# Attention followed by two gated feed-forward layers: another order of the first loads, splits and ScalarE steps, and sixteen filler matmuls on TensorE

## The diff under test

The q and k data of a unit are laid out pair by pair, so that one half of the bytes is enough for half of the pairs; unit 0 is loaded as two transfers with a wait for each. The q and k transfer of unit 1 goes ahead of the first two weight chunks, and other early transfers change places. Chunks 0, 1 and 2 are rounded by VectorE between its attention steps where ScalarE did it ahead of unit 0. Later ScalarE splits of chunks below 8 go ahead of an eviction. TensorE gets eight matmuls behind the scores of unit 1, and four each behind the transposes of steps 2 and 3; their result in PSUM bank 7 is not read.

```diff
@@ -27,7 +27,8 @@
 NC = 2
 TQ = NC * QB
 NU = B * S // TQ
-UQ, UK = NP * NC * QB, NP * NC * KEYS
+PQ, PK = NC * QB, NC * KEYS
+UQK = NP * (PQ + PK)
 N_T = QB // CHUNK
 N_M = NC * N_T
 N_VAR = 3
@@ -101,7 +102,6 @@
     return 6 + RING_AT["f", f] % 2 if f < F_LAST else (f - F_LAST) % 4
 
 
-SPLIT_FIRST = (0, 1, 2)
 SPLIT_AT = {4: 3, 5: 4, 6: 4, 7: 5, 8: 6, 9: 6, 10: 7, 11: 7, 12: 8, 13: 8, 14: 9, 15: 10, 16: 11}
 RAW_SLOT = [j % 3 if j < C_O else j % 2 for j in range(N_CHUNK)]
 RAW_PREV = [max([k for k in range(j) if RAW_SLOT[k] == RAW_SLOT[j]], default=None) for j in range(N_CHUNK)]
@@ -111,8 +111,8 @@
 def load_order():
 
 
-    first = [("qk", 0), ("chunk", 0), ("chunk", 1), ("qk", 1), ("chunk", 2), ("v", 0), ("chunk", 3),
-             ("qk", 2), ("v", 1), ("chunk", 4), ("qk", 3), ("chunk", 5)]
+    first = [("qk", 0), ("qk", 1), ("chunk", 0), ("chunk", 1), ("v", 0), ("chunk", 2), ("qk", 2), ("chunk", 3),
+             ("v", 1), ("qk", 3), ("chunk", 4), ("chunk", 5)]
     events = []
     for p in range(NU):
         events.append((p - QK_RING + 0.3, ("qk", p)))
@@ -167,7 +167,7 @@
 
 
         R_VL = R_B + 24 * KB
-        qk_sb = at("qk_sb", R_VL, [P, QK_RING, UQ + UK], F32)
+        qk_sb = at("qk_sb", R_VL, [P, QK_RING, UQK], F32)
         v_sb = at("v_sb", R_VL + 10 * KB, [P, V_RING, NC, H, D], F32)
         mask_b = at("mask_b", R_VL + 18 * KB, [P, MQ + MK], BF16)
         a_sb = at("a_sb", R_U, [P, A_RING, 2, NP, KEYS], F32)
@@ -278,6 +278,7 @@
         ident_ok = sem("ident_ok")
         edge_ok = sem("edge_ok")
         qk_in = [sem(f"qk_in{i}") for i in range(QK_RING)]
+        qk_first = sem("qk_first")
         v_in = [sem(f"v_in{i}") for i in range(V_RING)]
         raw_in = [sem(f"raw_in{i}") for i in range(3)]
         w_hi = sem("w_hi")
@@ -368,7 +369,11 @@
                 if p >= QK_RING:
 
                     sp.wait_ge(scored, p - QK_RING + 1)
-                sp.dma_start(qk_sb[:, p % QK_RING, :], qk[p, :, :]).then_inc(qk_in[p % QK_RING], 16)
+                c0 = 0
+                if p == 0:
+                    c0 = UQK // 2
+                    sp.dma_start(qk_sb[:, 0, 0:c0], qk[0, :, 0:c0]).then_inc(qk_first, 16)
+                sp.dma_start(qk_sb[:, p % QK_RING, c0:], qk[p, :, c0:]).then_inc(qk_in[p % QK_RING], 16)
 
             def load_v(p):
                 if p >= V_RING:
@@ -461,7 +466,10 @@
                     pe.wait_ge(mask_ok, 2)
                 if n >= 2:
                     pe.wait_ge(exped, 2 * NP * (n - 1))
-                pe.wait_ge(qk_in[s], 16 * (n // QK_RING + 1))
+                if n == 0:
+                    pe.wait_ge(qk_first, 16)
+                else:
+                    pe.wait_ge(qk_in[s], 16 * (n // QK_RING + 1))
                 i = n % ST
                 mk = MQ + KEYS * (0 if i == 0 else 2 if i == ST - 1 else 1)
                 for e in range(2):
@@ -472,10 +480,13 @@
                         mask_b[rows, mk:mk + KEYS].rearrange("p (j k) -> p j k", j=1).broadcast_to([D, NP, KEYS]),
                         start=True, stop=False)
                 for p in range(NP):
+                    if n == 0 and p == NP // 2:
+                        pe.wait_ge(qk_in[0], 16)
                     for c in range(NC):
                         for e in range(2):
                             rows = slice(D * e, D * e + D)
-                            at_q, at_k = (p * NC + c) * QB, UQ + (p * NC + c) * KEYS
+                            at_q = p * (PQ + PK) + c * QB
+                            at_k = p * (PQ + PK) + PQ + c * KEYS
                             last = nc.tensor.matmul(
                                 psum[QB * c:QB * c + QB, bank + e, p * KEYS:(p + 1) * KEYS],
                                 qk_sb[rows, s, at_q:at_q + QB], qk_sb[rows, s, at_k:at_k + KEYS],
@@ -513,16 +524,25 @@
                                 start=True, stop=True)
                 last.then_inc(attended, 1)
 
+            def keep_busy(times):
+
+                for _ in range(times):
+                    nc.tensor.matmul(psum[:, 7, 0:MQ + MK], mask_b[:, 0:MQ], mask_b[:, :], start=True, stop=True)
+
             for i in range(ATTN_STEPS):
                 u, v = f_slots(i)
                 if i < NU:
                     scores(i)
+                if i == 1:
+                    keep_busy(8)
                 if i == 3:
                     attend(0)
                 if u is not None:
                     f_tile(u)
                 if i >= 2:
                     transposes(i - 2)
+                if i == 2 or i == 3:
+                    keep_busy(4)
                 if v is not None:
                     f_tile(v)
                 if i >= 3:
@@ -657,12 +677,16 @@
                 take_max(i)
                 if i >= 1:
                     invert_sum(i - 1)
+                if i <= 1:
+                    split_hi(dve, i)
                 if i == 1:
-                    split_hi(dve, 3)
+                    split_hi(dve, 2)
                 if i == 3:
                     x_parts(0)
                 if i >= 2:
                     copy_transposed(i - 2)
+                if i == 2:
+                    split_hi(dve, 3)
             invert_sum(NU - 1)
             x_parts(9)
             copy_transposed(10)
@@ -823,18 +847,18 @@
             act.wait_ge(half_ok, 1)
             nc.scalar.activation(exp_warm[:, :], half_neg[:, :], ACT.Exp)
 
-            split_hi(act, 0)
-            split_hi(act, 1)
-            split_hi(act, 2)
             for i in range(NU):
                 u = f_slots(i)[0]
                 before = f_slots(i - 1)[1]
+                for j in SPLIT_AT:
+                    if SPLIT_AT[j] == i and j < C_SG:
+                        split_hi(act, j)
                 if before is not None:
                     evict(before)
                 if i >= 4:
                     copy_x(i - 3)
                 for j in SPLIT_AT:
-                    if SPLIT_AT[j] == i:
+                    if SPLIT_AT[j] == i and j >= C_SG:
                         split_hi(act, j)
                 set_bias(i)
                 exps(i, 0)
@@ -858,8 +882,8 @@
             evict(F_AT["u", 2, 0])
             gelu_v(3)
             evict(F_AT["v", 10])
+            copy_x(11)
             vn_hi_part(1)
-            copy_x(11)
             gelu_v(4)
             evict(F_AT["u", 2, 1])
             vn_hi_part(2)
@@ -996,12 +1020,12 @@
                 nc.gpsimd.tensor_tensor(rstd[:, i:i + 1], var_e[:, i:i + 1], half_neg[:, :],
                                         ALU.pow).then_inc(rstd_ok, 1)
 
-            for j in SPLIT_FIRST:
-                split_lo(pool, j)
+            split_lo(pool, 0)
+            split_lo(pool, 1)
             for i in range(NU):
                 normalise_rows(i)
-                if i == 0:
-                    split_lo(pool, 3)
+                if i <= 1:
+                    split_lo(pool, i + 2)
                 for j in SPLIT_AT:
                     if SPLIT_AT[j] == i + 1:
                         split_lo(pool, j)
@@ -1078,7 +1102,8 @@
 
     q_t = q.reshape(B, NP, 2, ST, NC, QB, D).transpose(0, 3, 2, 6, 1, 4, 5)
     k_t = windows(mem_k, k).reshape(B, NP, 2, ST, NC, KEYS, D).transpose(0, 3, 2, 6, 1, 4, 5)
-    qk = np.concatenate([q_t.reshape(NU, P, UQ), k_t.reshape(NU, P, UK)], axis=-1)
+    qk = np.concatenate([q_t.reshape(NU, P, NP, PQ), k_t.reshape(NU, P, NP, PK)], axis=-1)
+    qk = qk.reshape(NU, P, UQK)
     v_win = windows(mem_v, v).reshape(B, NP, 2, ST, NC, KEYS, D).transpose(0, 3, 5, 4, 1, 2, 6)
     return {
         "qk": c(qk),
```

## The program it belongs to

```python
# attention: q, k, v are (2, 8, 768, 64); chunks of 32 queries see 8 memory keys and a window of 56 keys
for c in range(24):
    k_full = concat([mem_k, k[:, :, l_start:r_end]]); v_full = concat([mem_v, v[:, :, l_start:r_end]])
    a = exp(scores - max(scores)); a = a / (sum(a) + 1e-09)      # scores = q_c @ k_full.T / 8
    out[:, :, chunk] = a @ v_full
# first layer: x is (2, 768, 512)
h = gelu_tanh(x @ w_in); u, v = h[..., :512], h[..., 512:]
v_n = (v - mean(v)) / sqrt(var(v) + 1e-06) * g_ln
x = x + (u * (einsum('ts,bsd->btd', w_sg, v_n) + b_sg)) @ w_out
# second layer
h = relu(x @ w_in2)
return (h * sigmoid(conv3_over_sequence(h)) @ w_out2)
```

## Where the time went without the edit

| what | value |
|---|---|
| median time of 3 runs | 346.78 us (346.77 to 347.94) |
| profiled execution, own time | 349.77 us |
| profiled execution, span | 348.0 us |
| TensorE busy | 331.5 us, 95% |
| VectorE, ScalarE, GpSimd busy | 50%, 46%, 34% |
| share of TensorE in the chain that ended last | 87% |

### Its profile

One profiled execution on the slowest core, in us unless ns is written; L12 is line 12 of the kernel. 1 busy time (PEld: TensorE's weight loads), 2 busy tenths in 40 slices (PEclk: granted clock), 3 DMA queues, 4 the chain that ended last, 5 costly groups with the idle time before them and its releaser, 6 DMA issues.

```text
span 348.0 us, 6235 instructions
## 1 busy us (share of the span) xinstructions
PE 331.5 (95%) x2508; PEld 301.3 (87%) x2508; DVE 174.6 (50%) x254; ACT 160.8 (46%) x429; POOL 117.8 (34%) x130
## 2 busy tenths in 40 slices
PE   5489799999999899999999999999999999999997
PEld 4367588888787799999999999999999988888886
DVE  2163244444446856997444433699999982000000
ACT  3774747776563864400002222788898762110101
POOL 3551615553422988875337876000000000000000
PEclk9558989999999999999999999999999999999999
DMA  7965736551111100121001322111200001101111
GB/s 254 277 217 171 227 89 214 195 193 49 47 49 44 65 2 0 30 62 30 3 0 30 81 72 62 30 30 32 60 33 1 0 2 60 60 32 60 43 48 63
DMA packets 10749, 26.26 MB, mean 75 GB/s; under 512 B 1496, under 2 KB 1760, under 8 KB 10720
## 3 DMA queue, kind: packets, MB, share of 16 engines
q1 hardware_dynamic: 10712, 25.85, 23.9%
q10 hardware_dynamic: 8, 0.01, 0.0%
HBM read 22.70 MB, written 3.15 MB: 74 GB/s over the span
## 4 chain that ended last, share of the span: by engine, by line
PE 87%; issue 4%; POOL 4%; DMA 3%; DVE 1%; ACT 0%; SPq 0%; POOLq 0%
PE psum L414 80%; PE psum L510 3%; DMA qk_sb<-qk 2%; PE psum L479 2%; POOL a_sb L983 2%; PE psum L496 2%; POOL wu_r L361 1%; DMA raw<-weights 1%; PE psum L469 1%; POOL wv_r L361 0%; DVE negmax L607 0%; DVE x_r L630 0%; DVE x_r L632 0%; ACT wv_r L350 0%; DVE bn L645 0%
## 5 line engine op out<-in xcount | busy, mean ns | idle before, releaser
L414 PE MATMUL psum<-y_r,i_hi 128*128 128x384 f32 x256 | 64.9, 334 | 0.0
L414 PE MATMUL psum<-sg_r,vn_r 128*128 128x384 f32 x288 | 50.1, 334 | 0.0
L414 PEld LDWEIGHTS psum<-sg_r,vn_r 128*128 128x128 f32 x288 | 49.9, 188 | 0.0
L414 PEld LDWEIGHTS psum<-y_r,i_hi 128*128 128x128 f32 x256 | 46.1, 188 | 0.0
L414 PE MATMUL psum<-y_r,i_lo 128*128 128x384 f32 x128 | 42.8, 334 | 0.0
L414 PE MATMUL psum<-x_r,wu_r 128*128 128x384 f32 x192 | 36.8, 342 | 4.1 <-POOL wu_r L361 2.0
L414 PE MATMUL psum<-wv_r,x_r 128*128 128x512 f32 x144 | 39.5, 427 | 0.5 <-DVE x_r L632 0.5
L414 PEld LDWEIGHTS psum<-x_r,wu_r 128*128 128x128 f32 x192 | 32.9, 188 | 5.9 <-POOL wu_r L361 2.3
L901 ACT ACTIVATE y_r<-yw 128x384 fp32r<-128x384 f32 x16 | 8.4, 526 | 63.3 <-DVE yw L711 63.3
L983 POOL TENSOR_TENSOR a_sb<-a_sb,rinv 128x384 f32<-128x384 f32 x24 | 19.4, 831 | 46.7 <-DVE rinv L616 46.7
L414 PEld LDWEIGHTS psum<-wv_r,x_r 128*128 128x128 f32 x144 | 28.6, 206 | 7.5 <-DVE x_r L632 0.7
(11 more groups left out here) (88 smaller groups left out, 557.1 us busy)
## 6 DMA issues: line engine op xcount, KB each, us to landing
raw<-weights SPq DMA_DIRECT2D x37, 256.0 KB, 2.6
qk_sb<-qk SPq DMA_DIRECT2D x12, 640.0 KB, 5.2
v_sb<-v_win SPq DMA_DIRECT2D x12, 384.0 KB, 3.6
result<-ob SPq DMA_DIRECT2D x11, 256.0 KB, 2.0
b_bc<-b_sg SPq DMA_DIRECT2D x1, 384.0 KB, 3.7
result<-ob SPq DMA_DIRECT2D x2, 128.0 KB, 1.7
mask_in<-masks ACTq DMA_DIRECT2D x1, 6.5 KB
mask_in<-masks SPq DMA_DIRECT2D x1, 6.5 KB
```

The source lines that it names most:

```text
L414: last = nc.tensor.matmul(psum[0:m, bank, 0:n], stat(a, t), mov(b, t), start=(t == 0 and i == 0), stop=(t == tiles - 1 and i == 2))
```

## On the chip

Change in run time: -1.4%.

The changed kernel took 343.5 us in the median of four runs (341.28 to 344.38), the kernel before 347.18 us beside it (346.77 to 347.94). The two medians differ by 3.7 us, or 1.1%. The ratio on record, here and for each experiment, is estimated from the executions in the fast state and is not the quotient of the two medians; it is 0.9864 with a 95% interval of 0.9825 to 0.9902. So the kernel became faster by 1.1% to 1.4%, and the interval excludes 1. The profiled execution took 344.38 us against 349.77 us, with spans of 342.6 and 348.0 us, a difference of 5.4 us. That pair overstates the change: the profiled execution of the kernel before is 1.8 us slower than the slowest of its four runs.

What follows compares the result with a forecast made beforehand. The start was taken as held by ScalarE's early splits and unit 2's q and k transfer, with TensorE waiting and at half clock, then full from 60 us. 4.2 + 1.3 - 0.5 = 5.0 us saved, so 341.8 us, range 338.5 to 344.6.

Steps and rivals of the forecast that it cites:

- + 4.2 for the moves: At the start, moved splits and transfers let the first v tile begin near 20.2 us instead of 24.44: 4.2 us saved.
- + 1.3 for the clock: TensorE's first v tile and products beside it: 2.1 and 0.6 us if 2.4 GHz holds; even chance, worth 1.3 us.
- - 0.5 given back: The first u tile still waits for GpSimd's last split of its weights, which may give back 0.5 us.
- TensorE is busy without a gap from 60 us on, so an early microsecond reaches the end.: From 60 us TensorE is busy at the full clock, so an early microsecond saved should reach the end; no separate size.
- The first half of the step: ScalarE sets unit 0's bias at about 7.3 us, 3.6 us earlier; GpSimd's first normalising, behind a split, eats part.
- The second half: The q and k transfer of unit 2, issued ahead of chunk 3, comes 3 us earlier.
- The fillers cost nothing where TensorE waits.: The fillers sit in TensorE's early waits and cost nothing there; gaps of 1 to 2 us remain.
- The way to slower: DMA full, chunks late, clock falls, sixteen slow fillers before useful work: about 2 us more, 348.8 us; slower by over 0.5%: 0.03.

## Looking back

### Why the prediction was right, and which of its terms were wrong

**The main cause** is the sixteen filler matmuls, and in the profiled executions they act through TensorE's clock. In the kernel before, TensorE waits for q and k data in the first 15 us, its granted clock falls to 0.50 (the 1.2 GHz level) and stays there to about 29 us. With the fillers in those waits it is at 1.00 (2.4 GHz) from 15 us, until a wait near 36 us. The work between the scores of unit 3 and the first v tile then takes 3.76 us instead of 5.41, and that v tile 3.01 instead of 5.14: 3.7 us. Three pairs of kernels that differ in the fillers alone put them at 0.7%, 0.8% and 1.1%, or 2.4 to 3.9 us: on the kernel before (ratio 0.9932, 0.9886 to 0.9979), on the kernel before with one ScalarE swap (0.9887 with, 0.9967 without) and on the whole change (0.9864 with, 0.9975 without, where the two intervals do not meet). The second cause is small and lies far from the fillers: one `copy_x` that goes ahead of a `vn_hi` part on ScalarE ends a wait of 1.6 us in front of the late u tiles. With that pair put back alone the kernel took 346.29 us, a ratio of 0.9948 instead of 0.9864, and the wait was there again. 3.7 and 1.6 make 5.3 of the 5.4 us between the two profiled spans; the medians differ by less, as the profiled execution of the kernel before took longer than any of its four runs.

That the clock carries the gain is shown where there is a trace, and not beyond. Of the 44 further runs of the kernel before that count for the ratios, 13 had a mean granted clock of 0.995, which leaves under 2 us for the clock to cost (an estimate, 0.005 x 348), and still took 348.0 us in the median; the changed kernel's three runs at 0.994 and 0.995 took 341.28, 343.08 and 343.91. No trace shows what those 13 runs lost.

The prediction said 341.8 us, a gain of 5.0 us from 346.78. The measured 343.5 us, a gain of 3.7 us by the medians or 4.7 by the ratio (0.0136 x 347.18), lies within its range. That is luck in good part: of its three terms, + 4.2 for the moves, + 1.3 for the clock and - 0.5 given back, the profiled executions show about 0, + 3.7 and 0, and a fourth of + 1.6 that it did not have. The errors cancel.

- *TensorE is busy without a gap from 60 us on, so an early microsecond reaches the end.* The use made of it was right: the 3.7 us gained at the first u tile, 38.06 instead of 41.79, are still 3.7 us at the v tile that began at 60.61 before and 56.87 after. But the row that it was read from ends at 100 us, and at 112.80 us TensorE stood for 1.62 us.
- *The moved splits and transfers start the first v tile 4.2 us earlier.* Wrong, and this is the step that failed. The whole change without the fillers had its first v tile at 25.41 us, against 24.44 before, and 4.2 us would be 1.2% of the time, where the moves come out at -0.1% with an error near 0.4% (0.9975 with, 0.9967 without, both with the swap). The first half of the step held at its start alone: the bias of unit 0 came at 6.70 instead of 10.96. Of these 4.3 us VectorE's inverse of unit 0 kept 1.9 (12.22 instead of 14.14), as it stands behind the maximum of unit 1, whose q and k data landed at 9.2 us, no earlier than before; and GpSimd's first normalising (the rows below, before and after) kept 0.4, as it stands behind a weight split that ended at 14.05:

```profile
...
14.43 1.69 POOL L983 TENSOR_TENSOR a_sb<-a_sb,rinv 128x384 f32<-128x384 f32 x2 [2.04 <-DVE rinv L616]
...
```

```profile
...
14.01 1.79 POOL L1007 TENSOR_TENSOR a_sb<-a_sb,rinv 128x384 f32<-128x384 f32 x2
...
```

  The second half, that the q and k transfer of unit 2 would land 3 us earlier, failed in this execution: it was issued at 5.70 instead of 7.99, flew 9.4 us instead of 7.0, and the scores behind it began at 15.26 instead of 15.15. The DMA engines were busy to 0.96 and 0.93 in the two windows from 5 to 15 us and moved no more: 242 GB/s on average over the first 15 us, 260 before. The first weight chunk came later, and reached its split at 10.37 instead of 5.61. The rows of the sync engine's queue after the change (L389 a chunk, L376 q and k) show what that did:

```profile
...
5.70 0.57 SPq L376 DMA_DIRECT2D qk_sb<-qk  x1
12.17 0.33 SPq L389 DMA_DIRECT2D raw<-weights  x1
...
13.01 0.43 SPq L376 DMA_DIRECT2D qk_sb<-qk  x1
...
```

Chunk 3 waits until chunk 0 is split, and q and k of unit 3 stand behind chunk 3. They were issued at 13.01 instead of 11.13. So in this execution the start that ScalarE won was used up. It is not always so: with the same order of loads, in the three other kernels that have it, the scores of unit 2 began at 12.58, 13.96 and 15.48 us, and with the old order in four kernels between 15.15 and 16.46. The execution with 12.58 moved 340 and 332 GB/s from 5 to 15 us, where this one moved 280 and 276. The page "DMA: Bandwidth & Descriptors" of the Trainium skill says, in its section "Issuing engines are not separate DMA queues", that transfers started by the scalar, sync or gpsimd engine run on the same 16 DMA engines and interleave. The longer flight of the transfer that was issued earlier fits with such sharing, but SyncE issued all of these transfers, so no run here tests what the page says of different issuing engines.

- *The clock is an even chance, worth 1.3 us.* The mechanism was right and the size too small: 3.7 us. The prediction counted 2.1 us for the v tile and 0.6 us for what stands beside it, and halved the sum. The v tile gave 2.13 us, and scores, attention product and transposes ahead of it 1.65. It also treated the short gaps that remain as likely to lose the clock again; in all four traces with sixteen fillers (the change with and without the swap, the kernel before with fillers, with and without it) the clock was at 1.00 between 20 and 25 us, although in two of them it had been at 0.66 and 0.72 between 15 and 20. With only the first eight fillers it was at 0.50 between 15 and 20 us in the profiled execution, and the kernel took 345.95 us, a ratio of 0.9939 (0.9900 to 0.9977). The page "TensorE: Matmul & The Clock Gate" of the Trainium skill (Part 1, The HAM clock gate) says that the gate sets the clock by how busy the array has been recently, and has the levels of 1.2 and 2.4 GHz. The trace agrees: after the eight mask matmuls that nobody reads the granted clock of the changed kernel was 1.00 from 15 to 20 us, and in the same kernel without fillers 0.50.
- *The fillers cost nothing where TensorE waits.* Right for the profiled execution: the eight ended at 14.17 and the next scores began at 15.26; the last four ended at 22.73, 0.1 us before the v tile. In two other executions with fillers the scores of unit 3 began directly behind the four ahead of them, at 18.08 and 19.60 us, so a tenth or two may be lost there.
- *The first u tile's wait for GpSimd gives back 0.5 us.* Wrong: it was 2.0 us before and after, and the tile kept all 3.7 us, because the exponentials in front of its last split moved with the v tile.
- *The late ScalarE order had no term at all.* It was worth 1.6 us. TensorE's waits over the whole span before the change have the row, `PE psum L414 <- ACT x_f`, but the prediction read the change as one to the first units, whose work ends long before.
- *The way to slower* (chunks late, clock low, fillers at the low level in front of useful work) had a true part, the late chunks, but the clock rose, and the fillers ran where TensorE would have waited.

What stays open: whether the moves are worth a few tenths of a per cent. In the profiled executions the scores of unit 3 began at 19.03, 19.60, 19.74 and 20.15 us with the old order of loads, and at 16.55, 18.08, 19.10 and 19.99 with the new one. That is too wide for four against four. With the sixteen fillers in place the first v tile began at 22.86 and 21.84 us with the moves and at 23.91 and 23.46 without, so beside the fillers the moves may bring the start forward by 1 us or so. The times allow, without fillers, anything from about half a per cent lost to half a per cent won, and beside them 0.2% won (0.9864 against 0.9887), with an error near 0.5%. Nor is it known which of the moves does what: the layout, the order of loads and the place of the splits were only run together.

### What to carry to other kernels

Where TensorE waits for data and then works at the low clock, price the clock before the wait: look at the granted clock of each window, and at how much of the chain in it is TensorE's own work. A few matmuls on data that is already there, placed behind the wait's start and again in the later gaps, can be worth more than moving the loads, as here, where the DMA engines were full and a transfer that was issued 2.3 us earlier landed no earlier. Before a gain at one place is carried along, look at what stands behind it in the order of each engine: 4.3 us at ScalarE were 0.4 us at GpSimd. And read the waits over the whole span, not only where the change seems to act: a swap of two lines some 80 us later was worth 1.6 of the 5.4 us between the profiled spans.

### What the runs showed of the hardware that was not expected

- The clock fell again at short waits, but not every time. After the first u tile, with idle times of about 0.5 and 2.0 us, the next v tile took 4.24 us in the kernel before, 3.58 us after the change, 4.61 us with fillers alone and 3.02 us with fillers and swap, for the same twelve matmuls. This is up to 1.6 us between executions of nearly the same start. How much of the spread of the times it makes is not shown.
- The mean granted clock of a run does not order the times as one would think. In the 44 runs of the kernel before that count for the experiments' ratios, the medians were 349.4 us at 0.966 (13 runs), 347.7 us at 0.975 (7) and 346.1 us at 0.980 (3), as expected, but 348.0 us at 0.995 (13). The one run at 1.000 took 344.97 us. No trace of a run at 0.995 is kept, so its loss is open.
- Transfers of the same size varied much in the first microseconds with no change to them: with the new order of loads the scores of unit 1 began at 6.90, 7.95, 9.29 and 9.83 us in four kernels that are the same up to there.
